# A softmax normalised out of PSUM, and a feed-forward activation done twice by ScalarE in an attention and feed-forward kernel

### Which function is being tuned?

```python
def attention(q, k, v):            # q, k, v: (2, 8, 576, 64)
    s = scale * q_d @ k_d.T         # q_d, k_d, v_d: mean over groups of 4 positions
    a = np.exp(s - s.max(-1))
    out_d = (a / (a.sum(-1) + 1e-09)) @ v_d
    # the same softmax on all positions, masked to |i - j| < 4, gives out_local
    return np.repeat(out_d, 4, axis=2) + out_local

x = attention(q, k, v)              # as (1152, 512)
h = x @ w_in                        # first layer: 512 -> 2048
g = h * (1.0 / (1.0 + np.exp(-h)))  # Silu
x = g @ w_out                       # 2048 -> 512
for e in range(4):                  # second layer, four experts, 512 -> 1024 -> 512
    out += p[:, e:e + 1] * (np.maximum(x @ w1[e], 0.0) @ w2[e])
```

### What does the change do?

The exponentials of the downsampled scores are written back into their PSUM bank, and the multiplication by the reciprocal sums reads them there and writes `pd`. TensorE forms the next scores in that bank only after that multiplication. In the first feed-forward layer ScalarE writes Silu of the hidden tile rounded to `g_hi`, and then Silu of the same tile in full precision over the tile in PSUM; VectorE no longer casts, and subtracts `g_hi` from the PSUM copy. The buffer `g_act` is gone.

```diff
--- before.py
+++ after.py
@@ -74,7 +74,6 @@
             return sb(name, shape, F32, att)
         qk_raw = asb("qk_raw", [P, 2, S + SW])
         att.close()
-        g_act = sb("g_act", [P, 2, NB])
         g_hi = sb("g_hi", [P, GB, NB], F32R)
         g_lo = sb("g_lo", [P, GB, NB], F32R)
         pr = sb("pr", [P, T // P, E])
@@ -405,18 +404,15 @@
                 act.activation(sc, sc, ACT.Exp, scale=SCALE).then_inc(exp_done, 1)
 
             def exp_down(n):
-                par = n % 2
                 act.wait_ge(mxd_done, n + 1)
                 act.activation(nbd[:, :], mxd[:, :], ACT.Copy, scale=-SCALE_D).then_inc(nbd_done, 1)
                 act.wait_ge(nbd_done, n + 1)
                 if n >= 1:
                     act.wait_ge(rsde_done, n)
-                if n >= 2:
-                    act.wait_ge(pd_turned, n - 1)
                 for i in range(4):
                     h, half = i // 2, i % 2
-                    act.activation(pd[:, par, i, :], ps[0:HQ, SDB + h, half * SD:half * SD + SD],
-                                   ACT.Exp, bias=nbd[:, i:i + 1], scale=SCALE_D,
+                    sc = ps[0:HQ, SDB + h, half * SD:half * SD + SD]
+                    act.activation(sc, sc, ACT.Exp, bias=nbd[:, i:i + 1], scale=SCALE_D,
                                    accum_out=rsd[:, i:i + 1]).then_inc(expd_done, 1)
 
             def evac_up(n):
@@ -452,9 +448,10 @@
                 act.wait_ge(h_full, t + 1)
                 if not isinstance(t, int) or t >= GB:
                     act.wait_ge(l2_done, t - GB + 1)
-                if not isinstance(t, int) or t >= 2:
-                    act.wait_ge(g_ready, t - 2 + CREDIT + 1)
-                act.activation(g_act[:, f % 2, :], ps[:, HB + f % 4, 0:NB], ACT.Silu).then_inc(silu_done, 1)
+                h = ps[:, HB + f % 4, 0:NB]
+                act.activation(g_hi[:, f % GB, :], h, ACT.Silu).then_inc(ghi_done, 1)
+                act.wait_ge(ghi_done, t + 1)
+                act.activation(h, h, ACT.Silu).then_inc(silu_done, 1)
 
             def hidden2(t, f):
                 act.wait_ge(h_full, t + 1)
@@ -563,8 +560,12 @@
                 dve.wait_ge(rsde_done, n + 1)
                 dve.reciprocal(rrd[:, :], rsde[:, :]).then_inc(rrd_done, 1)
                 dve.wait_ge(rrd_done, n + 1)
-                dve.tensor_tensor(pd[:, par, :, :], pd[:, par, :, :],
-                                  rrd[:, :].unsqueeze(2).to_broadcast([HQ, 4, SD]), ALU.mult).then_inc(pd_ready, 1)
+                if n >= 2:
+                    dve.wait_ge(pd_turned, n - 1)
+                dve.tensor_tensor(pd[:, par, :, :].rearrange("p (h a) j -> p h a j", h=2),
+                                  ps[0:HQ, SDB:SDB + 2, 0:2 * SD].rearrange("p h (a j) -> p h a j", j=SD),
+                                  rrd[:, :].rearrange("p (h a) -> p h a", h=2).unsqueeze(3)
+                                  .to_broadcast([HQ, 2, 2, SD]), ALU.mult).then_inc(pd_ready, 1)
 
             def final(n):
                 dve.wait_ge(up_done, n + 1)
@@ -586,9 +587,7 @@
             def hidden1(t, f):
 
                 dve.wait_ge(silu_done, t + 1)
-                dve.tensor_copy(g_hi[:, f % GB, :], g_act[:, f % 2, :]).then_inc(ghi_done, 1)
-                dve.wait_ge(ghi_done, t + 1)
-                dve.tensor_tensor(g_lo[:, f % GB, :], g_act[:, f % 2, :], g_hi[:, f % GB, :].bitcast(F32),
+                dve.tensor_tensor(g_lo[:, f % GB, :], ps[:, HB + f % 4, 0:NB], g_hi[:, f % GB, :].bitcast(F32),
                                   ALU.subtract).then_inc(g_ready, 1)
 
             dve.wait_ge(band_set, 2)
@@ -706,7 +705,7 @@
             def scores_down(n):
                 pe.wait_ge(qkd_ready, 2 * n + 2)
                 if n >= 1:
-                    pe.wait_ge(expd_done, 4 * n)
+                    pe.wait_ge(pd_ready, n)
                 for half in range(2):
                     for h in range(2):
                         rows = slice(D * h, D * h + D)
@@ -772,7 +771,7 @@
                 stage(s - 2, values)
                 if s == N:
                     pe.wait_ge(xlo_done, XHALF)
-                    pe.wait_ge(expd_done, 4 * N)
+                    pe.wait_ge(pd_ready, N)
                     in1(0, 0)
                 stage(s - 1, turn_p1)
```

### Where does the old version spend its time?

One profiled execution on the slowest core, in us unless ns is written; L12 is line 12 of the kernel. 1 busy time (PEld: TensorE's weight loads), 2 busy tenths in 40 slices (PEclk: granted clock), 3 DMA queues, 4 the chain that ended last, 5 costly groups with the idle time before them and its releaser, 6 DMA issues.

```text
span 692.7 us, 11813 instructions
## 1 busy us (share of the span) xinstructions
PE 677.3 (98%) x4625; PEld 628.9 (91%) x4625; DVE 207.3 (30%) x339; ACT 162.2 (23%) x337; POOL 165.1 (24%) x115
## 2 busy tenths in 40 slices
PE   7899998999999999999999999999999999999997
PEld 6788898999999999999999999999989898989896
DVE  6968286332223222212121212121212121221211
ACT  4544443311111123432111241111331110101110
POOL 5758176700000015463000262000460000000000
PEclk9857899999999999999999999999999999999999
DMA  8754333400000003243000041000130000000001
GB/s 258 184 161 119 88 121 98 147 1 0 1 1 1 0 28 123 91 137 107 0 0 0 31 151 62 0 0 0 61 122 0 0 0 0 0 10 36 32 13 45
DMA packets 11228, 38.59 MB, mean 56 GB/s; under 512 B 1536, under 2 KB 1536, under 8 KB 11200
## 3 DMA queue, kind: packets, MB, share of 16 engines
q1 hardware_dynamic: 11200, 38.19, 17.8%
HBM read 35.83 MB, written 2.36 MB: 55 GB/s over the span
## 4 chain that ended last, share of the span: by engine, by line
PE 93%; DVE 2%; POOL 2%; issue 1%; ACT 1%; DMA 0%; DVEq 0%; POOLq 0%; SPq 0%; ACTq 0%
PE ps L751 42%; PE ps L808 29%; PE ps L792 13%; PE ps L730 3%; PE ps L693 1%; PE ps L654 1%; PE ps L737 1%; POOL x_lo L316 1%; PE ps L700 1%; PE ps L713 1%; POOL wa_lo L323 1%; PE ps L651 1%; PE ps L659 1%; DVE rsde L562 1%; DMA w_raw<-w 0%
## 5 line engine op out<-in xcount | busy, mean ns | idle before, releaser
L613 DVE SCALAR_TENSOR_TENSOR g_lo<-ps,g_hi 128x384 fp32r<-128x384 f32 x96 | 53.6, 558 | 270.5 <-ACT g_hi L462 270.5
L462 ACT ACTIVATE g_hi<-ps 128x384 fp32r<-128x384 f32 x96 | 47.2, 491 | 301.0 <-PE ps L751 301.0
L323 POOL TENSOR_TENSOR wa_lo<-w_raw,wa_hi 128x1024 f32 (+1 forms) x24 | 57.4, 2394 | 226.1 <-ACT wa_hi L365 225.7
L751 PE MATMUL ps<-x_hi,wa_hi 128*128 (+1 forms) x288 | 97.4, 338 | 0.0
L751 PE MATMUL ps<-x_hi,wb_hi 128*128 (+1 forms) x288 | 97.3, 338 | 0.0
L751 PE MATMUL ps<-x_lo,wb_hi 128*128 (+1 forms) x288 | 97.3, 338 | 0.0
L751 PE MATMUL ps<-x_hi,wa_lo 128*128 (+1 forms) x288 | 97.2, 338 | 0.0
L751 PE MATMUL ps<-x_hi,wb_lo 128*128 (+1 forms) x288 | 97.1, 337 | 0.0
L751 PE MATMUL ps<-x_lo,wa_hi 128*128 (+1 forms) x288 | 97.0, 337 | 0.0
L323 POOL TENSOR_TENSOR wb_lo<-w_raw,wb_hi 128x1024 f32 x24 | 57.8, 2416 | 104.8 <-ACT wb_hi L365 104.5
L589 DVE CAST g_hi<-g_act 128x384 fp32r<-128x384 f32 x48 | 29.9, 623 | 120.8 <-ACT g_act L457 120.8
(11 more groups left out here) (95 smaller groups left out, 964.6 us busy)
## 6 DMA issues: line engine op xcount, KB each, us to landing
w_raw<-w SPq DMA_DIRECT2D x48, 512.0 KB, 3.5
qk_raw<-qk SPq DMA_DIRECT2D x8, 579.0 KB, 6.1
v_win<-vw SPq DMA_DIRECT2D x16, 216.0 KB, 4.8
v_raw<-vr SPq DMA_DIRECT2D x8, 288.0 KB
out<-o_acc SPq DMA_DIRECT2D x9, 256.0 KB, 2.0
pr<-probs SPq DMA_DIRECT2D x1, 18.0 KB, 5.6
```

What stands on the lines that cost most here:

```text
L323: pool.tensor_tensor(lo[:, at, :].rearrange("p o n -> p (o n)"), w_raw[:, s, :], hi[:, at, :].rearrange("p o n -> p (o n)").bitcast(F32), ...
L462: act.activation(g_hi[:, f % GB, :], ps[:, HB + f % 4, 0:NB], ACT.Relu).then_inc(relu_done, 1)
L613: dve.scalar_tensor_tensor(out=g_lo[:, f % GB, :], in0=ps[:, HB + f % 4, 0:NB], scalar=0.0, in1=g_hi[:, f % GB, :].bitcast(F32), op0=ALU.m ...
L751: ins = pe.matmul(dst, w[:, f % HALF, c], x[:, kt, at], start=(kt == 0 and i == 0), stop=(kt == KT - 1 and i == 2))
```

### How fast was the old version?

| | |
|---|---|
| median of 3 runs | 693.53 us (692.84 to 697.09) |
| profiled execution | 694.59 us, span 692.7 us, mean granted clock 0.969 |
| PE busy | 677.3 us (98%) |
| DVE busy | 207.3 us (30%) |
| ACT busy | 162.2 us (23%) |
| POOL busy | 165.1 us (24%) |
| PE busy, granted clock, 20 to 40 us | 17.83 us, 0.72 |
| the same, 40 to 60 us | 19.17 us, 0.67 |
| the same, 60 to 80 us | 19.06 us, 0.68 |
| the same, 100 to 120 us | 17.50 us, 0.91 |
| the same, 180 to 260 us | 80.00 us, 1.00 |
| DVE cast into g_hi (L589), undisturbed | 0.36 us |
| DVE step rsde (L562) in the chain of waits at 52 us | 3.73 us; elsewhere 0.40 us |

### What did the forecast say?

The prediction took the matrix engine to bound the kernel from about 113 us on, leaving gains only before. About 4.7 us at the entry plus 1.2 us in the attention made 5.9 us: 693.5 to 687.6 us, range 683 to 693.

### Faster or slower?

About level: a run takes 0.45% less time than it did.

The change took 690.33 us (median; 686.87 to 693.72) against 693.77 us before: a ratio of 0.9955, interval 0.9936 to 0.9974, or 3.1 us less (1.8 to 4.4; the two medians lie 3.4 us apart). The profiled execution has a span of 688.5 us.

A forecast was written before the change was run, and what follows sets the result against it.

The forecast's parts named there:

- the steady stretch: From about 113 us to the end: the matrix engine sets the time, so second Silu and dropped cast cost nothing.
- The entry is worth about 4.7 us: Entry into the first layer: waits of 3.1 us go and most of 1.8 us of low clock comes back.
- 3.1 us of waits: Entry into the first layer: TensorE waited 3.1 us in two places for stretched subtractions; all of it counted as gain.
- most of 1.8 us of low clock behind the longer one: Entry, behind the longer wait: matmul groups of 3.09 and 2.92 us should return towards 2.08 and 2.12 us.
- The forecast's 5.1 us for one tile's passes before: Entry: one hidden tile's Silu, cast and subtraction, said to fall from 5.1 us to near 1.6 us with hand-overs.
- Reading from PSUM is what protects the passes: First layer and attention: PSUM reads stay unstretched; subtraction 557 to 559 ns in 96 cases, multiplication near 0.75 us.
- The attention part gives 1.2 us: Attention before the first layer: 1.2 us gained, little of VectorE's saving being on the path as TensorE is nearly always busy.
- VectorE saves roughly 7 us on the multiplication: Attention, multiplication into pd: from a median of 1.18 us, once 3.47 us, to near 0.75 us each time.
- The strongest way to the other side: Attention: a stretched small step delays the multiplication, TensorE stops up to 3 us in a few pairs; 698 us, slower 0.03.

### Why the forecast time held, and one of its terms did not

The main cause of the outcome is the entry into the first layer. There VectorE's cast and subtraction of a hidden tile had all operands in SBUF and took 2.41 and 2.59 us beside GpSimd's subtractions, while TensorE stood. The change leaves one subtraction there, which reads PSUM and took 0.56 us beside the same GpSimd work. With the first-layer part alone the kernel took 0.9938 of the time before (4.3 us less, 2.2 to 6.4), so this part suffices for the gain. The full change gave 0.9955 (3.1 us less, 1.8 to 4.4), and the attention part alone gave no gain clear of noise.

**Nothing is won in the steady stretch.** The forecast said that the second Silu and the dropped cast cost and give nothing from 113 us on, since TensorE sets the time. Right: VectorE's busy time fell by 38.2 us and ScalarE's rose by 22.2 us, and TensorE is busy for 80.00 us of 80 between 180 and 260 us, before and after. The 5.2 us that the profiles differ by are complete 42 us behind the first matmul of the first layer.

**The entry is worth about 4.7 us: 3.1 us of waits, and most of 1.8 us of low clock behind the longer one.** Right in cause and nearly in size. From the first matmul of the first layer to the end the profiles have 616.0 us before and 610.9 us after, 5.2 us less. The parts of the change kept to this line: 612.0 us with the first-layer part alone, 615.8 us with the attention part alone. The clock came back as forecast: two groups of twelve matmuls that took 3.09 and 2.92 us behind the wait take 2.08 and 2.12 us without it, which is 1.8 us. With the 3.1 us of waits that makes 4.9 of the 5.2 us. The forecast's 5.1 us for one tile's passes before should have been 5.5 us (0.48, 2.41 and 2.59); it doesn't matter, since the sum counts the waits and not the passes.

**Reading from PSUM is what protects the passes.** Right. With one Silu kept and the cast left with VectorE, but read from PSUM, the kernel took 0.9945 of the time before, the cast 0.55 to 0.56 us in all 48 cases, and 611.4 us stood behind the first matmul. The second Silu isn't needed for the gain. In the attention the small step ahead of the multiplication, which prepares the row sums for the reciprocal, stayed in SBUF and was stretched. The Trainium skill, page "SBUF — State Buffer", section "SBUF: two separate sides", calls it an exclusive lock of one port pair between VectorE's instructions with two SBUF inputs, or in a two-port mode, and GpSimd's. By that rule the traces agree: that step, stretched to 3.99 us, ended at 53.91 us, as GpSimd's subtraction did at 53.89 us, and none of the four kinds of pass that got an operand in PSUM (cast, subtraction, multiplication, the small step) was stretched again.

**The attention part gives 1.2 us, as VectorE saves roughly 7 us on the multiplication.** This is the step that failed, and its 1.2 us had no row behind it. The multiplication did fall to 0.75 us in each of the eight pairs, from 13.5 to 6.0 us. But VectorE saved only 1.0 us: the tiny step before it, 72x4 numbers and 0.17 us when undisturbed, took 13.5 us in eight instead of 7.0 us. GpSimd's work was hardly shorter (busy 165.1 us before, 162.7 us after), and VectorE met it one instruction earlier. The forecast had seen that this step keeps its SBUF operands and treated its stretch as unchanged; it should have asked what will meet GpSimd once the multiplication no longer does. With that step's result put into PSUM as well, it took 0.16 us each time, and the kernel 685.82 us against 690.96 us for the full change beside it. How much of that came from the waits that went and how much from a clock that stayed up longer is open.

**The strongest way to the other side: the next downsampled scores now wait for the multiplication, up to 3 us in a few pairs, and the kernel ends at 698 us.** The mechanism is there, and so is the size of a single wait, but not the total. TensorE waited for the multiplication for 2.8 us in two pairs, and in a second profile of the same kernel for 2.9 us in one pair; the kernel took 690.33 us and not 698 us. The attention part alone took 1.0022 of the time before (0.9994 to 1.0051), and the new wait alone, in the kernel before, 1.0015 (0.9985 to 1.0045). So a cost of up to 3 us is possible and none is shown. Removing the wait by putting every second pair's scores in other free PSUM columns was not tried.

In sum: 4.7 us forecast and 4.3 to 5.2 us found at the entry; 1.2 us forecast and no gain found in the attention (that part alone took 1.5 us more, which is not clear of noise). The total was 3.1 us (1.8 to 4.4) in place of 5.9 us. The time of 690.33 us lies in the forecast range because the larger term was right, and because the range was wide: it allowed for anything from 0.5 to 10.5 us less than 693.5 us, far more than the failed 1.2 us.

### What carries over to other kernels?

When one VectorE instruction is stretched by GpSimd, moving its operand to PSUM protected that instruction alone; the wait passed to the neighbour that still had all operands in SBUF, though it works on four numbers per partition. So look at the whole run of dependent steps, and move each that is left in SBUF. Moving the small step alone was not tried. Compare the sum over the run (small step and multiplication: 20.5 us before, 19.5 us after, 7.3 us once both were protected), not the one instruction. Split the span also at a mark that both kernels have, such as the first matmul of a stage: the stretch behind it was 610.8 to 612.0 us in the five profiles with the first-layer reads in PSUM and 615.8 to 616.0 us in the three without, while the whole time of one kernel varied by some 7 us from one execution to the next.

### What did the runs show of the hardware?

- A TENSOR_SCALAR over 4 numbers in each of 72 partitions, SBUF to SBUF, took 0.17 us at its shortest and up to 3.99 us beside GpSimd, through two GpSimd instructions in a row (1.41 and 2.34 us). With its output in PSUM and its input still in SBUF it took 0.160 to 0.162 us in all eight pairs.
- In the trace that step began at 49.92 us, while GpSimd was in an earlier instruction (49.49 us, 0.72 us long). It did not finish when that one did, but only with the next two, which began at 50.18 and 51.55 us. So in this trace GpSimd started two further instructions while VectorE's step was under way and held up.
- One more pass at the entry still has all its operands in SBUF: the multiplication that normalises the probabilities, 128x36 numbers. It took 2.19 to 2.22 us in all eight profiles beside GpSimd's subtraction of weights, and in the kernel after a subtraction into g_lo followed right behind it. TensorE has no wait there after the change, and what moving it would give was not tried.
- Silu over 128x384 from PSUM took 475 ns written back in place to its bank and 488 ns (mean) rounded into SBUF.
- TensorE's granted clock changes between executions of one kernel while its program is the same: over 20 to 40 us the full change had 0.83 in one profile and 0.57 in the other.
